# Choosing the first expert from half of the tokens and computing its first tile while routing ends

## The chip, the cores and the metric

The kernel runs on one core of a Trainium2 chip. The time is the device time of one launch in microseconds (us). TensorE is written PE in the profile, VectorE DVE, ScalarE ACT, GpSimd POOL and SyncE SP; a q behind a name is that engine's instruction queue. PE has its own weight loads, written PEld. The comparison is between the kernel before and the kernel after one change, on the same kind of chip.

## The reference, cut to what matters

```python
# 4 batches, 8 heads, 768 tokens, head size 48: 3072 tokens of 384 values
state = zeros; for t in range(768):                 # linear attention with decay w and bonus u
    y[t]  = r[t] @ (state + (u * k[t]) (x) v[t])
    state = w * state + k[t] (x) v[t]
# mixture of experts: each token goes to one of 8 experts
logits = x @ w_gate; e = argmax(logits); gate = softmax(logits)[e]
out[token] = gate * (relu(x[token] @ w1[e]) @ w2[e])     # 384 -> 1024 -> 384
# dense layer: 384 -> 2048 -> 384 with ELU between
return elu(x @ w_in) @ w_out
```

All of it is float32. The kernel splits each operand into a high and a low part and forms three products, so each product stands three times in the profile.

## The kernel before, in words

Attention works in 24 chunks of 128 tokens (`n` = 0 to 23, six per batch, `batch(b, ...)` on each engine). After each batch of chunks the tokens are routed: DVE's `choose` makes a one-hot row per token, PE's `ranks` counts how many earlier tokens went to the same expert, DVE's `place` turns that into a row of the DRAM buffer `x_sorted`, and POOL's `scatter_x` writes each chunk's tokens there by an indirect DMA. Each expert owns a region of `x_sorted`. The last two chunks are routed as a group of their own, behind the attention.

Beside the attention the weights of the first two experts are fetched and split in 24 pieces, one per chunk: SP's `raw_piece` (L404) loads a piece, ACT's `expert_highs` (L1029) makes the high part, POOL's `first_experts` (L549) the low part. They are experts 0 and 1, which are turns 0 and 1. Two places for weights exist, turn t uses place t mod 2.

Behind the last chunk the order is this. PE routes the last chunks, counts tokens per expert, and runs 34 matmuls on the identity (`WARM`, L1361). DVE reads the counts (`n_e`, L833), computes for each expert the row at which its tokens end (`fill_row`, L834), then, in a chain of small dependent instructions (`rlink`), the row of each tile of 128 tokens (`tile_row`), the turn and weight place of each tile (`tile_turn`, `tile_slot`), and what other engines need later. Because an expert's last tile is only partly full, 128 rows of zeros are written behind each expert's tokens: SP issues four of these fills (L427) and ACT four (L1103). Each needs one load of a register from memory (L426, L1102). ACT waits for all scatters and one fill, and loads the first tile (`load_x(0, 0)`, L1091); it loads the second when all fills have landed.

There are 31 tiles (`SLOT_TILES`). For tile i, PE transposes it (`x_pose`, L1370), multiplies with w1 (`up`, L1375 to L1377), transposes the result (`h_pose`, L1400) and multiplies with w2 (`down`, the same lines, called one tile later). In program order PE does up(i), x_pose(i+1), down(i-1), h_pose(i). `up` and `down` begin by loading two registers (L1380, L1381). ACT loads tile i+2 in iteration i (`next_x`, L1097), but tiles 2 and 3 are loaded in the opening. From turn 2 on POOL splits an expert's weights (`expert_split`) once the expert two turns earlier is finished; SP brings them in as four DMAs of 768 KB (`load_raw`, L437). The first of these, `load_raw(2)`, waits until tile 1 has landed (`xg_in[1]`).

SP issues its instructions in program order, so a DMA behind a wait or behind fills waits with them. The same holds for ACT's loads, which stand in one stream with its activations.

Of the kernel before, what the change touches and what calls it, by code (L numbers as in the profile page):

```python
# [29 lines left out]
P = 128  # L30
# [26 lines left out]
WARM = 34  # L57
# [22 lines left out]
def build(nc, rT, kT, vT, kn, vn, wcol, ucol, w_gate, w12, w_in, w_out, out):  # L80
    ctx = ExitStack()
    with ctx:
# [16 lines left out]
        tile_row = keep("tile_row", [P, NI], I32)  # L99
        fill_row = keep("fill_row", [P, E], I32)  # L100
# [28 lines left out]
        maskf = at("maskf", [P, C], F32)  # L129
        r_in = two(at, "r_in", [P, G, C])  # L130
        k_in = two(at, "k_in", [P, G, C])
# [20 lines left out]
        pos_i = [at(f"pos_i{i}", [P, NC], I32) for i in range(3)]  # L152
# [4 lines left out]
        att_end = at_end()  # L157

# [25 lines left out]
        below = rt("below", [P, E, E], F32)  # L184
# [4 lines left out]
        active = rt("active", [P, E], F32)  # L189
        turn_e = rt("turn_e", [P, E], F32)  # L190
        who_f = rt("who_f", [P, E], F32)
# [49 lines left out]
        rev_e = view(7, E, NC * E + 2 * NC)  # L241
        ps_x = view(6, G * (2 * DH + E)).rearrange("p (g d) -> p g d", g=G)


        class s:
# [22 lines left out]
            tables_ready = sem("tables_ready")  # L268
            table_T = sem("table_T")
# [28 lines left out]
            counted = sem("counted")  # L298
            route = sem("route")
            fill_rows_ok = sem("fill_rows_ok")  # L300
            fill_in = sem("fill_in")
            fills_in = sem("fills_in")
# [42 lines left out]
            raw0_in = [sem("raw0_in0"), sem("raw0_in1")]  # L345
# [6 lines left out]
        def piece(t, b, c, kind):  # L352

            flat = t[:, :, :, :, :].rearrange("p s a h f -> p (s a) h f")
            return flat[:, bass.ds(b, 1), kind, PIECE * c:PIECE * c + PIECE].rearrange("p o f -> p (o f)")
# [5 lines left out]
        def _(sp):  # L361
# [37 lines left out]
            def raw_piece(b, c, fresh):  # L399

                n = NC * b + c
                if not fresh:
                    sp.wait_ge(s.split_lo, n - 1)
                sp.dma_start(piece(w_raw0, b, c, 1),  # L404
                             w12[bass.ds(n, 1), :, :].rearrange("o p f -> p (o f)")).then_inc(s.raw0_in[c % 2], 16)

            def batch(b, fresh, last):

                for c in range(NC):
                    n = NC * b + c  # L410
                    if not (last and c == NC - 1):
                        load_rk(n + 1, (c + 1) % 2, fresh and c == 0)
                    if not (fresh and c == 0):
                        load_v(n, c % 2, fresh and c < 2)
                    raw_piece(b, c, fresh and c < 2)
# [3 lines left out]
            batch(0, True, False)  # L419
            with sp.Fori(1, B - 1) as b:  # L420
                batch(b, False, False)
            batch(B - 1, False, True)

            def fill(e, done):

                row = sp.value_load(fill_row[0:1, e:e + 1], min_val=0, max_val=(E + 1) * REG - P)  # L426
                sp.dma_start(x_sorted[bass.ds(row, P), :], zeros[:, :]).then_inc(done, 16)  # L427

            def load_raw(turn, fresh):
                e = turn if fresh else sp.value_load(turn_expert[0:1, bass.ds(turn, 1)], min_val=0, max_val=E - 1)  # L430
# [17 lines left out]
            sp.wait_ge(s.placed, 3)  # L448
# [24 lines left out]
        def _(pool):  # L473
# [24 lines left out]
            def routing_tables():  # L498
# [3 lines left out]
                pool.memset(below[:, :, :], 1.0).then_inc(s.ident_ok, 1)  # L502
# [86 lines left out]
            for b in range(B):  # L589
                batch(b, b == 0, b == B - 1)  # L590
                if b == 0:
                    routing_tables()
# [423 lines left out]
        def _(act):  # L1016
# [89 lines left out]
            for e in range(E // 2, E):  # L1106
                fill(e)
# [445 lines left out]
```

## Time and profile before

| | us |
|---|---|
| median of 3 runs | 893.02 (891.3 to 894.51) |
| profiled execution, device time | 892.58 |
| profiled execution, span | 890.9 |
| PE busy | 859.4 (96% of the span) |
| DVE, ACT, POOL busy | 408.4, 246.9, 401.1 |

The span goes from the first to the last instruction of one execution; 1.68 us of that execution's time lie outside it. The page gives busy times, and the chain that ended last says which engine the end waited for. The attention ends near 151 us, the tiles run from 170 to 475 us, the dense layer to the end. Times in the rows are us from the start of the span.

### The profile page before, as it was taken

The page shows a single profiled execution, that of the slowest core. Times are in us where ns is not written, and L with a number is a line of the kernel's source. Part 1 is how long each engine was busy: PE and PEld are TensorE (multiplying, and loading weights), DVE is VectorE, ACT ScalarE, POOL GpSimd, SP SyncE. Part 2 cuts the span into 40 slices and gives each one's busy share as a digit, 9 for nine tenths or more (in the row PEclk, how much of TensorE's full clock was granted, in tenths as well). Part 3 has the DMA queues.
Part 4 walks back from the last instruction along what each step waited for, and adds up shares of the span by engine and source line. Part 5 has one row for each costly group of instructions (what it writes and reads, how often), then busy time and mean ns, then how long its engine had stood idle before and what let it go on. Part 6 is the DMA issues. An engine that isn't in the chain of part 4 may idle for free.

```text
span 890.9 us, 17035 instructions
## 1 busy us (share of the span) xinstructions
PE 859.4 (96%) x5339; PEld 780.2 (88%) x5339; DVE 408.4 (46%) x822; ACT 246.9 (28%) x513; POOL 401.1 (45%) x287
## 2 busy tenths in 40 slices
PE   6999998899999999999999999999999999999996
PEld 5988987788998998998988999999899998999995
DVE  7888886525543535444335553333333332233221
ACT  3333332122221221221223433332223232332231
POOL 7787885026753736446201333423422532423424
PEclk9999999899999999999999999999999999999999
DMA  6988993523544333255111000100100100000000
GB/s 183 240 234 248 251 264 131 180 105 126 177 155 139 116 107 137 91 185 188 42 54 54 18 19 1 54 19 1 46 27 0 44 27 0 35 0 0 36 2 36
DMA packets 48992, 83.98 MB, mean 94 GB/s; under 512 B 6816, under 2 KB 27040, under 8 KB 48544
## 3 DMA queue, kind: packets, MB, share of 16 engines
q1 hardware_dynamic: 35232, 59.80, 22.4%
q10 hardware_dynamic: 10624, 13.83, 4.7%
q0 software_dynamic: 3072, 9.46, 2.9%
q8 instruction: 43, 0.70, 0.3%
q14 instruction: 21, 0.17, 0.1%
HBM read 65.92 MB, written 17.15 MB: 93 GB/s over the span
## 4 chain that ended last, share of the span: by engine, by line
PE 80%; issue 11%; POOL 3%; DVE 2%; DMA 2%; SPq 1%; POOLq 0%; another core or an unknown queue 0%; ACT 0%; DVEq 0%; ACTq 0%
PE bank L1375 10%; PE bank L1377 10%; PE bank L1376 10%; PE bank L1453 5%; PE bank L1454 5%; PE bank L1455 5%; PE bank L1472 5%; PE bank L1473 5%; PE bank L1474 5%; PE bank L1400 3%; PE bank L1253 3%; PE bank L1298 2%; PE bank L1312 2%; PE bank L1287 2%; PE bank L1264 2%
## 5 line engine op out<-in xcount | busy, mean ns | idle before, releaser
L632 POOL TENSOR_TENSOR glo<-gf,ghi 128x512 fp32r<-128x512 f32 x96 | 124.0, 1292 | 303.1 <-ACT ghi L1196 303.0
L980 DVE TENSOR_SCALAR he<-he 128x512 f32<-128x512 f32 x96 | 41.0, 427 | 240.1 <-ACT he L1214 240.0
L1214 ACT ACTIVATE he<-bank 128x512 f32<-128x512 f32 x96 | 57.4, 598 | 252.6 <-PE bank L1455 252.6
L1472 PE MATMUL bank<-wout_hi,ghi 128*128 128x384 f32 x376 | 126.5, 336 | 0.3 <-issue 0.3
L1473 PE MATMUL bank<-wout_lo,ghi 128*128 128x384 f32 x376 | 126.2, 336 | 0.0
L1474 PE MATMUL bank<-wout_hi,glo 128*128 128x384 f32 x376 | 126.2, 336 | 0.0
L1453 PE MATMUL bank<-x2hi,win_hi 128*128 128x512 f32 x288 | 115.0, 399 | 0.0
L1454 PE MATMUL bank<-x2lo,win_hi 128*128 128x512 f32 x288 | 113.5, 394 | 0.0
L1455 PE MATMUL bank<-x2hi,win_lo 128*128 128x512 f32 x288 | 113.3, 393 | 0.0
L1375 PE MATMUL bank<-w_sb,hThi 128*128 x248 | 85.7, 346 | 2.5 <-issue 2.5
L1377 PE MATMUL bank<-w_sb,hTlo 128*128 x248 | 83.2, 335 | 0.0
L1376 PE MATMUL bank<-w_sb,hThi 128*128 x248 | 83.1, 335 | 0.0
L1375 PE MATMUL bank<-w_sb,xhi 128*128 x186 | 76.2, 410 | 2.2 <-DVE xlo L869 1.5
L1472 PEld LDWEIGHTS bank<-wout_hi,ghi 128*128 128x128 f32 x376 | 70.6, 188 | 4.7 <-issue 0.7
L1473 PEld LDWEIGHTS bank<-wout_lo,ghi 128*128 128x128 f32 x376 | 70.6, 188 | 3.9
L1377 PE MATMUL bank<-w_sb,xlo 128*128 x186 | 73.7, 396 | 0.0
L1376 PE MATMUL bank<-w_sb,xhi 128*128 x186 | 73.0, 392 | 0.0
L1474 PEld LDWEIGHTS bank<-wout_hi,glo 128*128 128x128 f32 x376 | 70.6, 188 | 0.0
L984 DVE SCALAR_TENSOR_TENSOR gf<-bank,he 128x512 f32<-128x512 f32 x96 | 66.4, 692 | 3.7
L1455 PEld LDWEIGHTS bank<-x2hi,win_lo 128*128 128x128 f32 x288 | 54.1, 188 | 12.6
L1130 ACT ACTIVATE hThi<-bank 128x512 fp32r<-128x512 f32 x62 | 33.6, 595 | 106.1 <-PE bank L1400 106.1
L1453 PEld LDWEIGHTS bank<-x2hi,win_hi 128*128 128x128 f32 x288 | 54.2, 188 | 9.1 <-issue 0.4
(183 smaller groups left out, 1510.9 us busy)
## 6 DMA issues: line engine op xcount, KB each, us to landing
w_raw_up<-w SPq DMA_DIRECT2D x12, 768.0 KB, 6.0
w_raw_down<-w SPq DMA_DIRECT2D x12, 768.0 KB, 6.9
w_raw<-w SPq DMA_DIRECT2D x24, 256.0 KB
xg<-x_sorted ACTq DMA_DIRECT2D x31, 193.0 KB, 3.1
y_rows<-ye ACTq DMA_DIRECT2D x31, 192.5 KB, 2.6
k_in<-kT SPq DMA_DIRECT2D x48, 96.0 KB, 3.0
r_in<-rT SPq DMA_DIRECT2D x48, 96.0 KB, 3.1
kn_in<-kn SPq DMA_DIRECT2D x24, 192.0 KB
```

The source lines that it names most:

```text
L632: pool.tensor_tensor(glo[f % GS][:, :], gf[f % 2][:, :], ghi[f % GS][:, :].bitcast(F32), ALU.subtract).then_inc(s.g_lo, 1)
L984: dve.scalar_tensor_tensor(gf[f % 2][:, :], bank[1 + f % 2][:, :], 0.0, he[f % 2][:, :], ALU.max, ALU.add).then_inc(s.g_done, 1)
L1214: act.activation(he[f % 2][:, :], bank[1 + f % 2][:, :], ACT.Exp).then_inc(s.exp_done, 1)
L1375: pe.matmul(out, hi, w, start=first, stop=False)
L1376: pe.matmul(out, hi, w_low, start=False, stop=False)
L1377: return pe.matmul(out, lo, w, start=False, stop=last)
L1453: pe.matmul(bank[1 + f % 2][:, :], win_hi[:, k, cols], x2hi[par][:, k, :], start=(k == 0), stop=False)
L1454: pe.matmul(bank[1 + f % 2][:, :], win_hi[:, k, cols], x2lo[par][:, k, :], start=False, stop=False)
L1455: last = pe.matmul(bank[1 + f % 2][:, :], win_lo[:, k, cols], x2hi[par][:, k, :], start=False, stop=(k == KD - 1))
L1472: pe.matmul(to, ghi[f % GS][:, rows], wout_hi[:, f, :], start=(f == 0), stop=False)
L1473: pe.matmul(to, ghi[f % GS][:, rows], wout_lo[:, f, :], start=False, stop=False)
L1474: last = pe.matmul(to, glo[f % GS][:, rows], wout_hi[:, f, :], start=False, stop=(f == KF2 - 1))
```

## The change

Once the first twelve chunks are counted (chunk 12), DVE picks among experts 1 to 7 the one with most tokens so far (`pick_first`). It becomes turn 0, and the others keep their order behind it. If it has at least 128 tokens, its first tile is complete and certain; else expert 0's first tile is taken, at turn 1. The rest of the small arithmetic for this is spread over chunks 13 to 17 (`turns_a` to `turns_e`). The first twelve weight pieces are expert 0's and go to place 1, the last twelve are the picked expert's and go to place 0; nothing is loaded in chunks 12 and 13, the pieces behind come two steps later, and the last two are split behind the last chunk. SP's chunk loop is unrolled.

ACT loads the certain tile in chunk 22. PE transposes it ahead of the last `rows_logits`, and does its `up` (with the last `ranks` and the final counts inside, after six matmuls) and its `down` (with `x_pose(1)` inside) before it waits for the tile table. The 34 matmuls on the identity are gone. In the first iteration of the loop, now tile 1, no `down` stands. The eight fills are all SP's now, in turn order, each with two register loads, one of which gives the address of the other: turns 0 and 1 are waited for by tile 1's load, turn 2 by tile 2's, all by tile 3's. `load_raw(2)` no longer waits for a tile's landing, and stands behind the eight fills.

```diff
# SP
+                if n == FIRST + 2:                       # FIRST = 12
+                    sp.wait_ge(s.first_ok, 1)
+                    expert = sp.value_load(first_expert[0:1, 0:1], min_val=0, max_val=E - 1)
+                    raw_piece(FIRST, expert)
+                if n < FIRST:
+                    raw_piece(n, None)
+                elif n >= FIRST + 2:
+                    raw_piece(n - 1, expert)
+            raw_piece(NT - 1, expert)
-            def fill(e, done):
-                row = sp.value_load(fill_row[0:1, e:e + 1], min_val=0, max_val=(E + 1) * REG - P)
+            def fill(turn, done):
+                e = sp.value_load(turn_expert[0:1, turn:turn + 1], min_val=0, max_val=E - 1)
+                row = sp.value_load(fill_row[0:1, bass.ds(e, 1)], min_val=0, max_val=(E + 1) * REG - P)
                 sp.dma_start(x_sorted[bass.ds(row, P), :], zeros[:, :]).then_inc(done, 16)
+            sp.wait_ge(s.turns_ok, 1)
             sp.wait_ge(s.fill_rows_ok, 1)
-            fill(0, s.fill_in)
-            for e in range(1, E // 2):
-                fill(e, s.fills_in)
+            for turn in range(2):
+                fill(turn, s.fill_in)
+            fill(2, s.fill2_in)
+            for turn in range(3, E):
+                fill(turn, s.fills_in)
             for c in range(XT):
                 sp.wait_ge(s.x_out[c], 16 * B // 2)
-            sp.wait_ge(s.xg_in[1], 16)
             load_raw(2, True)
# POOL, behind the last chunk
+            for m in (NT - 2, NT - 1):
+                first_experts(m)
             for c in range(LAST, NC):
                 scatter_x(B - 1, c, B)
# DVE
+            def pick_first():
+                tlink(dve.tensor_reduce(most[:, :], counts[:, 1:E], AX.X, ALU.max))
+                tlink(dve.scalar_tensor_tensor(from_first[:, 1:E], counts[:, 1:E], most[:, 0:1], rev_in[:, 1:E], ALU.is_equal, ALU.mult))
+                tlink(dve.tensor_reduce(rev_best[:, :], from_first[:, 1:E], AX.X, ALU.max))
+                tlink(dve.tensor_scalar(first[:, :], rev_best[:, :], -1.0, float(E), ALU.mult, ALU.add))
+                dve.tensor_copy(first_expert[:, :], first[:, :]).then_inc(s.first_ok, 1)
...
                     x_columns(n, c % 2, fresh and c < 2)
+                    if n == FIRST:
+                        pick_first()
+                    if FIRST < n <= FIRST + 5:
+                        (turns_a, turns_b, turns_c, turns_d, turns_e)[n - FIRST - 1]()
...
+            v_x(0, xlo_first, xhi_first, True)
             logits(NT - 1, NC - 1)
             choose(NT - 1, LAST, NC - LAST, B)
             place(LAST, NC - LAST, B, B - 1, True)
# ACT
+            def load_first_x():
+                act.wait_ge(s.turns_ok, 1)
+                for c in range(FIRST):
+                    act.wait_ge(s.x_out[c], 16)
+                row = act.value_load(first_tile_row[0:1, 0:1], min_val=0, max_val=(E + 1) * REG - P)
+                act.dma_start(xg_first[:, :], x_sorted[bass.ds(row, P), :]).then_inc(s.xg_in[0], 16)
...
-            for e in range(E // 2, E):
-                fill(e)
+            act.wait_ge(s.up_done, 2)
+            act.activation(hs[0][:, 0:512], bank[1][:, :], ACT.Relu).then_inc(s.relu_a, 1)
+            act.activation(hs[0][:, 512:1024], bank[2][:, :], ACT.Relu).then_inc(s.relu_v, 1)
+            act.wait_ge(s.fill_rows_ok, 1)
+            a_hT(0, 0, True)
             for c in range(XT):
                 act.wait_ge(s.x_out[c], 16 * B // 2)
-            act.wait_ge(s.fill_in, 16)
-            load_x(0, 0)
             act.wait_ge(s.rows_ok, 1)
-            act.wait_ge(s.fills_in, 16 * (E - 1))
+            act.wait_ge(s.fill_in, 32)
             load_x(1, 1)
+            act.wait_ge(s.fill2_in, 16)
             next_x(2, 0)
+            a_x(1, xhi[1], True)
+            a_relu(1, 1, True)
+            a_x(2, xhi[0], False)
+            a_hT(1, 1, True)
+            act.wait_ge(s.fills_in, 16 * (E - 3))
             next_x(3, 1)
# PE
+                if group in (1, B):
+                    for m in range(1 + g):
+                        pe.matmul(counts, allb[:, :], hot[par][:, m, :], start=(m == 0), stop=(m == g))
...
-            for _ in range(WARM):
-                pe.matmul(bank[2][:, 0:P], ident[:, :], ident[:, :], start=True, stop=True)
+            def first_up():
+                sl = pe.value_load(first_slot[0:1, 0:1], min_val=0, max_val=1)
+                pe.wait_ge(s.split_lo, 3 * PIECES)
+                pe.wait_ge(s.xlo_done, 1)
+                for half in range(2):
+                    for k in range(KD):
+                        if half == 0 and k == KD - 1:
+                            ranks(NC - LAST, B)
...
             x_pose(0, 0, 0, True)
+            rows_logits(NT - 1, (NT - 1) % 2, False)
+            pe.wait_ge(s.turns_ok, 1)
+            first_up()
+            h_pose(0, 0, True)
+            first_down()                        # x_pose(1) before its last two k
             pe.wait_ge(s.placed, 1)
-            for i in range(SLOT_TILES - 1):
-                up(i, i % 2, i == 0)
+            for i in range(1, SLOT_TILES - 1):
+                up(i, i % 2, False)
                 x_pose(i + 1, (i + 1) % 2, (i + 1) // XG, False)
-                if i:
+                if i > 1:
-                    down(i - 1, (i - 1) % 2, i == 1)
+                    down(i - 1, (i - 1) % 2, False)
-                h_pose(i, i % 2, i == 0)
+                h_pose(i, i % 2, False)
```

## Rows read from the trace of the kernel before

**Rows 1.** The page: busy time by engine, and shares of the chain.

```profile
PE 859.4 (96%) x5339; PEld 780.2 (88%) x5339; DVE 408.4 (46%) x822; ACT 246.9 (28%) x513; POOL 401.1 (45%) x287
...
PE 80%; issue 11%; POOL 3%; DVE 2%; DMA 2%; SPq 1%; POOLq 0%; another core or an unknown queue 0%; ACT 0%; DVEq 0%; ACTq 0%
```

**Rows 2.** Timeline of PE in the attention (start us, us, what, [idle before <-releaser]).

```profile
86.78 1.16 PE L1253 MATMUL bank<-r_s,k_s 48*128 48x128 f32 x16
...
92.54 1.16 PE L1253 MATMUL bank<-r_s,k_s 48*128 48x128 f32 x16
...
120.31 0.18 PE L1324 MATMUL bank<-hot,ltri 128*128 128x48 bf16 x1 [0.67 <-DVE hot L761]
```

**Rows 3.** Timeline of DVE: three waits in the attention, then small instructions.

```profile
79.19 0.69 DVE L713 TENSOR_TENSOR own<-vT_in,bank 128x512 f32<-128x512 f32 x1 [0.18 <-PE bank L1264]
...
91.71 0.69 DVE L713 TENSOR_TENSOR own<-vT_in,bank 128x512 f32<-128x512 f32 x1 [0.65 <-PE bank L1264]
...
97.47 0.69 DVE L713 TENSOR_TENSOR own<-vT_in,bank 128x512 f32<-128x512 f32 x1 [0.79 <-PE bank L1264]
...
158.47 0.17 DVE L834 TENSOR_TENSOR fill_row<-n_e,first_row 128x8 int32<-128x8 f32 x1
...
171.19 0.17 DVE L907 TENSOR_TENSOR active<-active,iota_e 128x8 f32<-128x8 f32 x1
...
171.39 0.23 DVE L908 TENSOR_TENSOR prev<-prev,active 128x64 f32<-128x64 f32 x1
```

**Rows 4.** Chain that ended last, 148 to 200 us (start us, us, what).

```profile
151.08 2.04 another core or an unknown queue
...
160.63 4.69 DMA x_sorted<-xt,pos_i
...
165.50 2.70 DMA xg<-x_sorted
...
177.38 6.09 DMA xg<-x_sorted
...
183.52 0.55 PE bank L1370 x3
```

**Rows 5.** Timeline of SP's queue from 150 us on.

```profile
159.60 4.24 SPq L427 DMA_DIRECT2D x_sorted<-zeros  x4
...
172.04 0.94 SPq L437 DMA_DIRECT2D w_raw_up<-w  x2
```

**Rows 6.** Instructions of L426: durations ns min/median/max, first and last start.

```profile
L426 SPq TENSOR_LOAD <-fill_row x4: 270/374/612, 158.7 to 162.5; - x4
```

**Rows 7.** Timeline of PE in the tiles.

```profile
170.25 0.50 PE L1375 MATMUL bank<-w_sb,xhi 128*128 x1 [1.46 <-DVE xlo L869]
...
178.76 0.50 PE L1375 MATMUL bank<-w_sb,xhi 128*128 x1 [0.73 <-issue]
...
185.31 0.44 PE L1375 MATMUL bank<-w_sb,hThi 128*128 x1 [1.24 <-issue]
...
190.37 0.47 PE L1375 MATMUL bank<-w_sb,xhi 128*128 x1
...
199.87 0.47 PE L1375 MATMUL bank<-w_sb,xhi 128*128 x1
```

**Rows 8.** Windows: us, busy of PE, PEld, DVE, ACT, POOL; PEclk, DMA share, GB/s.

```profile
154.00:155.00 1.00, 1.00 (x7) 1.00 (x8) 0.00 (x0) 0.00 (x0) 0.00 (x0) 0.65 0.00 0
...
160.00:161.00 1.00, 1.00 (x7) 1.00 (x6) 0.90 (x4) 0.00 (x0) 0.69 (x2) 0.50 0.50 187
...
171.00:172.00 1.00, 1.00 (x4) 0.77 (x4) 0.86 (x7) 0.00 (x0) 0.00 (x0) 0.68 0.36 131
...
174.00:175.00 1.00, 1.00 (x4) 0.77 (x4) 0.00 (x0) 0.00 (x0) 0.00 (x0) 0.61 0.98 324
```

**Rows 9.** Timeline of POOL: first casts of turns 4 and 5.

```profile
252.14 2.77 POOL L539 CAST w_sb<-w_raw_up 128x3072 fp32r<-128x3072 f32 x1 [4.76 <-PE bank L1377]
...
290.39 2.76 POOL L539 CAST w_sb<-w_raw_up 128x3072 fp32r<-128x3072 f32 x1 [14.38 <-PE bank L1377]
```

More of the change, by code:

```diff
@@ L183, in build @@
         iota_i = rt("iota_i", [P, NI], F32)
-        below = rt("below", [P, E, E], F32)
+        iota_m1 = rt("iota_m1", [P, NI], F32)
+        is_first = rt("is_first", [P, E], F32)
+        from_first = rt("from_first", [P, E], F32)
+        to_first = rt("to_first", [P, E], F32)
+        turn_of = rt("turn_of", [P, E], F32)
+        ahead = rt("ahead", [P, E, E], F32)
+        gap = rt("gap", [P, E], F32)
+        most = rt("most", [P, 1], F32)
+        rev_best = rt("rev_best", [P, 1], F32)
+        first = rt("first", [P, 1], F32)
+        first_1 = rt("first_1", [P, 1], F32)
+        pull = rt("pull", [P, 1], F32)
+        pull_first = rt("pull_first", [P, E], F32)
+        first_base = rt("first_base", [P, 1], F32)
+        pulled_at = rt("pulled_at", [P, 1], F32)
+        index = rt("index", [P, NI], F32)
         n_e = rt("n_e", [P, E], F32)
@@ L344, in build @@
             xg_in = [sem(f"xg_in{i}") for i in range(XG)]
-            raw0_in = [sem("raw0_in0"), sem("raw0_in1")]
+            raw0_in = [sem(f"raw0_in{i}") for i in range(4)]
             w_raw_in = [sem("w_raw_up_in"), sem("w_raw_down_in")]
@@ L397, in load_v, with raw_piece @@
                 sp.dma_start(v_in[slot][:, :], vn[n]).then_inc(s.v_in_s[slot], 16)
[L399 to L415, printed above, removed]
+            def raw_piece(m, expert):
+                if m > 3:
+                    sp.wait_ge(s.split_lo, m - 3)
+                row = m if expert is None else expert * (2 * PIECES) + (m - FIRST)
+                sp.dma_start(piece(w_raw0, m, 1),
+                             w12[bass.ds(row, 1), :, :].rearrange("o p f -> p (o f)")).then_inc(s.raw0_in[m % 4], 16)
@@ L1352, in _ @@
                 batch(b, b == 0, b == B - 1)
-            rows_logits(NT - 1, (NT - 1) % 2, False)
-            ranks(NC - LAST, B)
-            for m in range(1 + NC - LAST):
-                last = pe.matmul(bank[4][:, 0:E], allb[:, :], hot[0][:, m, :], start=(m == 0), stop=(m == NC - LAST))
-            last.then_inc(s.counted, 1)
-            for _ in range(WARM):
-                pe.matmul(bank[2][:, 0:P], ident[:, :], ident[:, :], start=True, stop=True)
-            pe.sem_inc(s.up_done, 1)
-            pe.sem_inc(s.down_done, 1)
             def x_pose(i, slot, use, fresh):
@@ L1401, in h_pose, with first_down @@
                     last.then_inc(s.h_posed, 1)
+            def first_up():
[6 more added lines that the diff above has]
+                            ranks(NC - LAST, B)
+                        cols = slice(F1 * k + 512 * half, F1 * k + 512 * half + 512)
+                        w = [w_sb[:, bass.ds(sl, 1), 0, kind, cols].rearrange("p o f -> p (o f)") for kind in range(2)]
+                        last = three(bank[1 + half][:, :], xhi_first[:, k, :], xlo_first[:, k, :], w[0], w[1], k == 0, k == KD - 1)
+                last.then_inc(s.up_done, 1)
+            def first_down():
+                sl = pe.value_load(first_slot[0:1, 0:1], min_val=0, max_val=1)
+                pe.wait_ge(s.split_lo, 4 * PIECES)
+                pe.wait_ge(s.hTlo_done, 2)
+                for k in range(KF1):
+                    if k == KF1 - 2:
+                        x_pose(1, 1, 0, False)
+                    cols = slice(D * k, D * k + D)
+                    w = [w_sb[:, bass.ds(sl, 1), 1, kind, cols].rearrange("p o f -> p (o f)") for kind in range(2)]
+                    last = three(bank[5][:, 0:D], hThi[0][:, k, :], hTlo[0][:, k, :], w[0], w[1], k == 0, k == KF1 - 1)
+                last.then_inc(s.down_done, 1)
             def down(i, slot, fresh, rows_between=False):
```

254 lines of the change are left out of this document (145 added, 109 removed).

## The prediction

> **What bounds the kernel now.** I read the page first: the reader is to see that PE is busy for 96% of the span and makes 80% of the chain that ended last [rows 1]. In the attention PE goes from chunk to chunk without a gap, 5.76 us each (92.54 - 86.78), while DVE has small waits; PE waits itself only once in six chunks, 0.67 us, for the one-hot rows [rows 2, 3]. In the tiles PE has no gap either: tile 2's up starts at 190.37, tile 3's at 199.87, a period of 9.50 us [rows 7]. Between lies the hole that this change aims at. The chain from 151 to 184 us shows it: 2.04 us that the profile puts on an unknown queue, the landing of the last scatter (160.63 + 4.69 = 165.3), tile 0's load (2.70), and only at 170.25 the first matmul of a tile; then one more load that PE waits for, issued at 177.38 and 6.09 us long [rows 4, 7]. The 34 identity matmuls fill part of the hole with work of no value.
>
> Tile 3's up is the anchor: before at 199.87, and from there both kernels do the same tiles at the same period. So I work out when it starts after the change.
>
> **Whether the certain tile exists.** POOL begins turn 4's weights at 252.14 and turn 5's at 290.39; 38.25 us is four tiles, other turns have three or four. Such an expert has about 260 to 512 tokens, so after half of the chunks the largest of seven has at least some 130 to 256, almost surely 128 or more [rows 9, 7]. If not, expert 0's tile is taken at the same cost.
>
> **Attention.** Seven counting matmuls in chunk 12 stand in PE's order; of their form (128x8, bf16) they are shorter than the 0.18 of L1324, and pipelined I take 0.2 us for all [rows 2]. DVE gets five small instructions after chunk 12 and two to four in each of the next five chunks. Linked ones start 0.20 us apart (171.19 to 171.39) [rows 3], so pick_first is 1.0 us and the others 0.4 to 0.85 each, about 4.0 in all. DVE waits 0.65 us in chunk 13 and 0.79 later for PE [rows 3], and its products have about a microsecond more until PE asks; that hides all but turns_e, which stands ahead of the chunk whose one-hot rows PE waits for and where DVE's wait is only 0.18 [rows 2, 3]: 0.45 us. Sum +0.7; bounds 0 and 4.0 (all of it exposed). SP holds its next loads until pick_first is done, about 1.3 us; they are needed several us later. The weight pieces are as many as before.
>
> **End of the attention.** Two effects of opposite sign. The last ranks now stand behind six matmuls of first_up. Up with its x_pose takes 9.50 - 5.06 = 4.44 us (down and h_pose 190.37 - 185.31 = 5.06) [rows 7], so a matmul of up about 0.24. At full clock the six end about when the one-hot rows come; but the granted clock fell to 0.65 in 154 to 155 and was still 0.50 in 160 to 161 [rows 8], and at half of it they take 1.4 us more and the ranks come late. I take +1.0 (0.3 to 1.5). The 2.04 us on an unknown queue [rows 4] is a single event in DVE's straight-line stream; the stream is now longer, so it may fall elsewhere, where there is cover. I count half, -1.0 (bounds -2.0 and 0). With the attention's +0.7 the fill rows, ready before at 158.6 [rows 3], shift by +0.7.
>
> **The fills.** Before, SP issued four in 4.24 us from 159.60, ACT four beside it [rows 5]; starts are 1.30 us apart, of which the register load alone is 0.27 to 0.61 [rows 6]. Now each fill has two loads, the second waiting for the first. A load with its checks is about 0.55 us when quick, so a fill takes 1.85 (bounds 1.75 and 2.4). First fill 159.60 + 0.7 + 0.65 = 160.95, eighth 7 x 1.85 later, 173.9; its issue, five waits and turn 2's register load are 1.4 us. So the first of turn 2's four weight DMAs starts at 175.3, against 172.04 [rows 5].
>
> **Tile 0 and tile 1.** First_up, two ReLUs, h_pose and first_down have room from 156 to about 168 even at a part of the clock. Tile 1's load waits for the scatters and two fills: scatter issue moves about 0.7, the DMA queues are less full now that fills are 1.85 us apart, so it is issued near 166 and lands at 168.6 (2.70) [rows 4]. Up(1) needs about 2.6 us behind that (x_pose, the last six matmuls, two register loads), so 171.2 as against up(0) at 170.25. Up(0) to up(1) was 8.5 us [rows 7], with about 1.4 lost to the low clock in 171 to 175 [rows 8]; I take 7.3, so up(2) starts at 178.5 and ends at 182.7. Tile 2's load comes early enough.
>
> **What is late next.** In the next iteration PE needs tile 3 at 182.7. Its load is issued by ACT behind h_pose(1) and behind the landing of all fills (eighth fill 173.9 + 2.5 + 0.7 = 177.1 at the earliest), in effect near 178.5. That is always after the four weight DMAs of 3 MB have been handed out. Before, the load issued 5.3 us behind the first of them landed at 183.5, 11.4 us after it, although the same kind of load takes 2.7 us on quiet queues [rows 4, 5]. So tile 3 lands at 175.3 + 11.4 = 186.7: PE stands for 4 us. Transposes and register loads follow, 183.5 to 185.31 before, 1.8 us [rows 4, 7]: down(1) starts at 188.5. Down and h_pose are 5.06. A pause of such length has brought the clock down each time: after the one that ended at 170.25 the windows show 0.68 and 0.61 at its ends, with two windows of 0.50 between, 1.7 us lost [rows 8]; I add 1.6. Tile 3's up starts at 195.2, 4.7 us before the 199.87 of now.
>
> Sum: the profiled execution of 892.58 (span 890.9 and 1.68 around it) becomes 887.9; the median shown is 893.02, 0.4 higher, so the time is 888.3. I say 888.2. The terms that carry it: one tile's period off the stage behind the hole (9.5) and the tighter opening (about 2.3), less 7.1 given back at tile 3.
>
> Here a rule of the Trainium skill speaks the other way. The page "DMA: Bandwidth & Descriptors", section "Queues, rings and completion order", says that each DMA engine takes turns between its queues packet by packet; by that a small load in ACT's queue would overtake SP's weights in progress. By the rule the wait at tile 3 would be gone and the sum would be rival A's. The trace does not bear it out: 6.09 us in place of 2.70.
>
> **Rivals.**
> A. Tile 3 is not held by the weights. Then up(3) = 178.5 + 9.5 = 188.0, 11.9 us ahead: 881.1. For it: the load is small and in another engine's queue, and comes early in the transfer rather than in its middle. Against it: the 6.09 us [rows 4]. The Trainium skill's packet rule, named above, is for it.
> B. DVE's additions aren't hidden. All 4.0 us on the path instead of 0.45: 891.7. For it: DVE's waits are under 0.8 us a chunk. Against: its results aren't asked for at once.
> C. The slower one: the clock. In the opening PE has four pauses (behind the attention, for the ReLUs and low parts, for tile 1, for tile 3). If the low clock stays from 154 until down(1), tile 0's and 1's and 2's up and two downs run at half speed: 4.44 x 3 + 5.06 x 2 = 23.4 us of work cost as much again, of which 4 us lie before tile 1 lands and 4 under the wait for tile 3: 15.4 on the path, less 1.6 counted already. 888.2 + 13.8 = 902.0. It is slower than before from about 5 us more of low clock than I count. Against it: the clock came back each time within about 4 us of dense work [rows 8].
> D. That it does not do what it says (no certain tile) is excluded above; the fallback costs the same.
>
> **Chances.** Forecast 0.68, with its own range 885 to 891; A 0.12; B 0.14; C 0.06. About 0.3% (2.7 us) is what a measurement of this kernel tells from no change. The forecast case is faster by more than that (under 890.3) in most of it, 0.60 of its 0.68; with A that is 0.72. The rest of the forecast and nearly all of B are within 0.3%: 0.21. C, and a small rest of B, are slower: 0.07. For the range: below 882 lies most of A, and above 893.5 lies C with a part of B, together under 0.2. The fill's bounds of 1.75 and 2.4 move the result by -0.7 and +3.9, the attention's and the unknown queue's lie within it as well. Range 882 to 893.5.
>
> **What would show it.** Right: eight fills of SP some 1.85 us apart; weight DMAs of turn 2 near 175; a wait of PE for `xg` before x_pose(3) of some 4 us near 183 to 187; a PE period in the attention of 5.76 us with at most 0.7 us more in all; tile 3's up near 195. Wrong: tile 3's load landing in under 4 us (then A), chunks 12 to 17 longer (B), PEclk at 0.50 over many us (C), or fills so far apart that the weights of turn 2 become late.

## The result, and the profile after

| | us |
|---|---|
| before, median of 13 runs | 891.24 (889.77 to 894.51) |
| after, median of 13 runs | 888.61 (887.12 to 890.54) |
| ratio | 0.9969 [0.9959, 0.9978] |
| after, profiled execution (span) | 887.12 (885.4), the fastest of its 13 |
| after, a second profiled execution (e11 below) | 889.11 (887.4) |

The change makes the kernel faster by 0.31%, 2.6 to 2.8 us. The time forecast, 888.2, is what came; the gain forecast was 4.8 us against a median that 13 runs put 1.8 lower. The page of the kernel after, busy time and the chain that ended last, answers to [rows 1]: PE still carries the end, and the waits are a few us between.

```profile
PE 853.1 (96%) x5278; PEld 772.2 (87%) x5278; DVE 411.7 (47%) x842; ACT 246.8 (28%) x514; POOL 399.3 (45%) x286
PE 79%; issue 11%; DVE 4%; POOL 3%; DMA 1%; SPq 1%; POOLq 0%; ACT 0%; ACTq 0%; DVEq 0%
```

**Attention.** The timeline of PE in the kernel after, chunks 15 to 19 (start, busy, line and operation, in brackets the idle time before it and its releaser). In this stretch [rows 2] have one wait, of 0.67 us, for the one-hot rows; here are four:

```profile
104.03 1.08 PE L1393 MATMUL bank<-am,v_in 128*48 128x128 f32 x16 [0.65 <-DVE am L743]
112.29 1.13 PE L1382 MATMUL bank<-r_s,state 128*128 128x128 f32 x8 [0.31 <-DVE xT L770]
115.94 1.08 PE L1393 MATMUL bank<-am,v_in 128*48 128x128 f32 x16 [0.73 <-DVE am L743]
123.04 0.18 PE L1422 MATMUL bank<-hot,ltri 128*128 128x48 bf16 x1 [1.27 <-DVE hot L798]
```

From chunk 11's first matmul to chunk 23's it was 70.55 us before and is 73.07: 2.5 us more. DVE is behind it, and not by the number of its instructions. Its timeline shows, of the added `turns_b` and of the fill rows:

```profile
99.29 0.55 DVE L847 SCALAR_TENSOR_TENSOR from_first<-is_first,first,from_first 128x8 f32<-128x8 f32 x1
99.87 1.20 DVE L848 SCALAR_TENSOR_TENSOR turn_of<-iota_e,from_first 128x8 f32<-128x8 f32 x1
101.11 0.23 DVE L849 TENSOR_TENSOR ahead<-turn_of 128x64 f32<-128x64 f32 x1
158.96 0.94 DVE L972 TENSOR_TENSOR fill_row<-n_e,first_row 128x8 int32<-128x8 f32 x1
```

and POOL's timeline at the same places:

```profile
98.55 1.26 POOL L558 TENSOR_TENSOR rk<-r_in,k_in 128x512 f32<-128x512 f32 x1
99.78 1.27 POOL L583 TENSOR_TENSOR w_sb<-w_raw,w_sb 128x512 fp32r<-128x512 f32 x1
157.33 2.54 POOL L583 TENSOR_TENSOR w_sb<-w_raw,w_sb 128x512 fp32r<-128x512 f32 x2 [1.87 <-ACT w_sb L1121]
```

Compare the ends. L847 ends at 99.84 and POOL's L558 at 99.81; L848 ends at 101.07 and POOL's L583 at 101.05; the fill rows end at 159.90 and POOL's pair at 159.87. The same fill row took 0.17 us before [rows 3]. These DVE instructions of 8 elements, with all their tensors in SBUF and started while POOL ran, end when POOL's instruction ends.

**The opening.** PE's timeline of the kernel after, first matmul of each block: up(0), h_pose(0), down(0), x_pose(1), up(1), up(2), x_pose(3), down(1), up(3). They answer to [rows 7].

```profile
155.92 0.49 PE L1462 MATMUL bank<-w_sb,xhi_first 128*128 x1 [0.28 <-issue]
161.28 1.15 PE L1487 MATMUL bank<-ident,hs 128*128 128x128 f32 x8 [0.69 <-ACT hs L1228]
165.30 0.68 PE L1462 MATMUL bank<-w_sb,hThi 128*128 x1 [2.87 <-DVE hTlo L938]
171.18 0.49 PE L1457 MATMUL bank<-ident,xg 128*128 128x128 f32 x3
173.01 0.49 PE L1462 MATMUL bank<-w_sb,xhi 128*128 x1 [0.26 <-issue]
179.90 0.50 PE L1462 MATMUL bank<-w_sb,xhi 128*128 x1 [0.75 <-issue]
185.99 0.55 PE L1457 MATMUL bank<-ident,xg 128*128 128x128 f32 x3 [1.70 <-DMA xg<-x_sorted]
187.61 0.43 PE L1462 MATMUL bank<-w_sb,hThi 128*128 x1 [1.07 <-issue]
194.22 0.47 PE L1462 MATMUL bank<-w_sb,xhi 128*128 x1
```

Up(3) starts at 194.22 instead of 199.87 and the rest takes 691.2 us, as before (691.0): the span's 5.5 us lie ahead of it. SP's and ACT's queues, and the chain's piece for tile 3's load, answer to [rows 4, 5]:

```profile
161.36 13.58 SPq L463 DMA_DIRECT2D x_sorted<-zeros  x8
176.40 1.02 SPq L473 DMA_DIRECT2D w_raw_up<-w  x2
177.62 1.25 SPq L473 DMA_DIRECT2D w_raw_down<-w  x2
```
```profile
166.18 2.47 ACTq L1199 DMA_DIRECT2D xg<-x_sorted  x2
180.00 0.34 ACTq L1199 DMA_DIRECT2D xg<-x_sorted  x1
```
```profile
180.00 5.95 DMA xg<-x_sorted
```

Tile 3's load was issued 3.6 us behind the first weight DMA and landed 5.95 us later, while the windows show 394 GB/s from 180 to 184. The windows of the kernel after (busy us of PE, PEld, DVE, ACT, POOL with their instructions, granted clock, DMA share, GB/s) also give the clock, beside [rows 8]:

```profile
165.00:168.00 3.00, 2.70 (x8) 2.71 (x9) 1.97 (x9) 0.00 (x0) 0.00 (x0) 0.50 0.38 103
168.00:171.00 3.00, 3.00 (x11) 3.00 (x11) 0.00 (x0) 0.00 (x0) 0.00 (x0) 0.50 0.70 229
180.00:184.00 4.00, 4.00 (x18) 3.21 (x18) 0.74 (x3) 0.00 (x0) 0.00 (x0) 1.00 1.06 394
188.00:192.00 4.00, 4.00 (x16) 4.00 (x15) 0.00 (x0) 0.00 (x0) 0.00 (x0) 0.57 0.04 14
```

It is 1.2 GHz (0.50) in nearly all of first_down, behind the 2.87 us in which PE waits for the low part, and again in down(1), behind the wait for tile 3. From 154 to 164 it was 2.4 GHz. The wait for the low part comes from DVE's order: `hTlo` stands behind the arithmetic of the tile table, which goes on from the fill rows at 158.96 to 163.7, so it begins only at 163.75, though h_pose(0) was done at 162.43 (DVE's timeline):

```profile
163.75 1.28 DVE L938 TENSOR_TENSOR hTlo<-bank,hThi 128x512 fp32r<-128x512 f32 x2
```

### The profile page after: what moved, and what is told of

It is laid out like the page before. It is cut to its first block, busy times and chain, and to the rows that moved or that the text cites. A ratio compares the mean times of both kernels' runs of the same rounds, so it can differ in the third digit from the quotient of the medians.

```text
span 885.4 us, 16841 instructions
## 1 busy us (share of the span) xinstructions
PE 853.1 (96%) x5278; PEld 772.2 (87%) x5278; DVE 411.7 (47%) x842; ACT 246.8 (28%) x514; POOL 399.3 (45%) x286
## 4 chain that ended last, share of the span: by engine, by line
PE 79%; issue 11%; DVE 4%; POOL 3%; DMA 1%; SPq 1%; POOLq 0%; ACT 0%; ACTq 0%; DVEq 0%
PE bank L1462 10%; PE bank L1464 10%; PE bank L1463 10%; PE bank L1574 6%; PE bank L1576 6%; PE bank L1575 6%; PE bank L1593 5%; PE bank L1594 5%; PE bank L1595 5%; PE bank L1487 3%; PE bank L1393 2%; PE bank L1348 2%; PE bank L1382 2%; PE bank L1407 2%; POOL glo L669 2%
## 5 line engine op out<-in xcount | busy, mean ns | idle before, releaser
L1462 PE MATMUL bank<-w_sb,hThi 128*128 x248 | 87.8, 354 | 5.2 <-DVE hTlo L938 2.9
L1463 PE MATMUL bank<-w_sb,hThi 128*128 x248 | 84.9, 342 | 0.0
L1462 PE MATMUL bank<-w_sb,xhi 128*128 x180 | 73.1, 406 | 1.0 <-issue 1.0
L1464 PE MATMUL bank<-w_sb,xlo 128*128 x180 | 70.5, 392 | 0.0
L1463 PE MATMUL bank<-w_sb,xhi 128*128 x180 | 70.0, 389 | 0.0
```

What stands on the lines that cost most here:

```text
L1462: pe.matmul(out, hi, w, start=first, stop=False)
L1463: pe.matmul(out, hi, w_low, start=False, stop=False)
L1464: return pe.matmul(out, lo, w, start=False, stop=last)
```

## The experiments

Each starts from the kernel after unless its name or its text says otherwise. A ratio is to the kernel before as timed with that run: its median was 890.08 us for e1 to e4, 892.19 for e5 to e7 and 892.12 for e8 to e11, on three chips. A difference between chips is not in the intervals. Positions are given from the first matmul of chunk 23, since the attention's length differs. The theory was T1: tile 3's load is slowed by turn 2's weights, which gives back about 6 us; and T2: DVE's choice waits for POOL. Their numbers:

| kernel | time, us | ratio to before [95%] | head(11) to (23) | x_pose(1) | up(3) |
|---|---|---|---|---|---|
| before (profile shown) | | | 70.55 | | 54.27 |
| e0, before again | 891.67 (one) | | 70.41 | | 52.42 |
| after | 888.61 | 0.9969 [0.9959, 0.9978] | 73.07 | 22.97 | 46.01 |
| e11, the change again | 889.00 | 0.9963 [0.9951, 0.9974] | 72.91 | 22.62 | 47.94 |
| e1, tile 3 first | 881.05 | 0.9908 [0.9893, 0.9924] | 72.89 | 21.90 | 40.16 |
| e2, constant order | 886.91 | 0.9965 [0.9953, 0.9977] | 70.58 | 21.86 | 47.63 |
| e3, choice in PSUM | 885.93 | 0.9959 [0.9945, 0.9972] | 71.22 | 21.76 | 46.85 |
| e4, e1 and identity work | 881.04 | 0.9898 [0.9883, 0.9913] | 72.84 | 20.45 | 39.56 |
| e5, e1 and e3 and early registers | 879.05 | 0.9861 [0.9844, 0.9879] | 71.21 | 20.96 | 39.22 |
| e6, weights ahead of fills | 887.88 | 0.9956 [0.9943, 0.9970] | 73.18 | 21.86 | 47.44 |
| e7, e5 and identity work | 879.76 | 0.9865 [0.9846, 0.9883] | 71.20 | 20.38 | 39.57 |
| e8, e5, less of it | 879.58 | 0.9861 [0.9845, 0.9878] | 71.22 | 20.22 | 39.73 |
| e9, fills in expert order | 887.88 | 0.9947 [0.9929, 0.9966] | 72.91 | 26.13 | 46.67 |
| e10, before, tile 2 first | 889.55 | 0.9970 [0.9956, 0.9983] | 70.42 | | 51.09 |

**e0_before_again.** No edit: is the 2.04 us wait of [rows 4] part of the kernel?

> The kernel before, unchanged, profiled once more. Its first profile had 2.04 us behind the attention that went to an unknown queue, and its execution was 1.3 us over the median. Theory (that wait is a chance event of some executions, so most of the pair of profiles' difference that exceeds the medians' 2.6 us is this): no such wait, the first tile matmul 22.6 us after the last chunk's first matmul instead of 24.65, device time near 890. Rival (it belongs to the kernel before and the change removes it by moving the code): it is there again, 2 us long at the same instruction.

It isn't. PE's timeline of this execution has tile 0's and tile 2's transposes as the profile shown had them; the wait on an unknown queue is absent, and the ranks, the fills (157.97, 11.45 us behind chunk 23's head against 14.00) and up(0) (23.20 against 24.65) come earlier:

```profile
167.72 0.55 PE L1370 MATMUL bank<-ident,xg 128*128 128x128 f32 x3 [2.73 <-DMA xg<-x_sorted]
182.72 0.55 PE L1370 MATMUL bank<-ident,xg 128*128 128x128 f32 x3 [0.33 <-DMA xg<-x_sorted]
```

So about 1.5 to 1.9 us of the shown profile were an event of that execution; comparing one profile with one profile overstates the change.

**e1_x3_first.** Turn 2's weights wait until tile 3's rows are there.

```diff
+            sp.wait_ge(s.xg_in[1], 32)
             load_raw(2, True)
```

> One wait is added to the changed kernel: SP issues the weight DMAs of turn 2 only when tile 3 has landed. Theory (tile 3's load is held behind the weights): PE's wait before x_pose(3) goes (186 - 184), and with it the register loads behind it and the low clock after it; down(1) starts near 184.6 instead of 187.6 and tile 3's up near 189.3 instead of 194.2; the time falls from 888.6 to about 884, ratio to before 0.992. Rival (the load is slow for another reason, or the lateness moves to turn 2's weights, which now come 7 us later): tile 3's up at 193 or later, or a new PE wait before tile 4 to 7, and a ratio near 0.997 as for the change itself.

The load goes out at 178.42, and the weights follow once it is in (SP's queue, then PE's timeline):

```profile
160.82 13.52 SPq L463 DMA_DIRECT2D x_sorted<-zeros  x8
181.66 1.02 SPq L473 DMA_DIRECT2D w_raw_up<-w  x2
```
```profile
182.54 0.49 PE L1458 MATMUL bank<-ident,xg 128*128 128x128 f32 x3
182.79 0.42 PE L1463 MATMUL bank<-w_sb,hThi 128*128 x1
```

No bracket stands behind either: PE doesn't wait, and the matmuls behind run at 2.4 GHz (down(1) with h_pose to up: 5.04 us, 6.61 in the kernel after). Up(3) comes 5.85 us sooner behind chunk 23, and what follows takes 691.2 us again: the weights, 5.3 us later, are not missed. Tile 3's load takes about 2.6 us now (median of the two loads in the DMA view from 170 to 190 us) instead of 5.95. The time is 881.05, where 884 was expected, and the ratio's interval does not touch that of the kernel after: 5.4 us by the ratios. T1 is shown. Of the 5.85 us, 1.1 are a shorter low clock in first_down, the rest the wait with its lost start (3.2) and the clock behind it (1.6). Against e11, the other profiled execution of the kernel after, it is 7.8 us.

**e2_fixed_turns.** The choice of the first expert and all of `pick_first` and `turns_a` to `turns_e` are left out; POOL writes the constants that they would give for this input.

```diff
-                    if n == FIRST: pick_first()
-                    if FIRST < n <= FIRST + 5: (turns_a, ...)[n - FIRST - 1]()
+                if b == 1: fixed_turns(3)        # POOL memsets of the same values
```

> Leaves out DVE's choice of the first expert: expert 3, which is what is chosen on these inputs, is written as a constant by POOL after chunk 11. The counting matmuls in chunk 12, SP's unrolled loop and the shifted weight pieces stay. Theory (the attention's loss of 2.6 us comes from DVE's additions): the last chunk's first matmul moves from 148.2 back to about 145.9, time 886.2, ratio 0.994. Rival (SP's held loads or the shifted weight pieces slow the attention): it stays near 148 and the ratio near 0.997.

The attention is as short as before (70.58, with the counting matmuls in it), which puts the 2.5 us on DVE's added work. The ratio, though, does not follow: 0.9965 against 0.9969, where 0.994 was expected. SP's queue, ACT's and PE's timelines:

```profile
174.75 1.02 SPq L473 DMA_DIRECT2D w_raw_up<-w  x2
```
```profile
177.29 0.34 ACTq L1175 DMA_DIRECT2D xg<-x_sorted  x1
```
```profile
185.11 0.90 PE L1433 MATMUL bank<-ident,xg 128*128 128x128 f32 x3 [3.58 <-DMA xg<-x_sorted]
```

Tile 3's load takes 7.8 us instead of 5.95; it now enters the transfer 2.5 us behind its start and not 3.6. PE waits 3.58 instead of 1.70, and down(1) behind the longer wait runs at the low clock for longer (6.66 us to h_pose against 5.82; 4.25 in e1). Tile 3's landing is 9.6 to 10.4 us behind the first weight DMA in all of after, e2, e3 and e11, so a load that is issued sooner behind this DMA does not land sooner. But the DMA itself comes 28.2 us behind chunk 23 in after and in e2 alike: a shorter attention moves the transfer and the landing with it, and the wait does not swallow it. Counted from chunk 23, up(3) of e2 (47.63) lies between the two executions of the kernel after, 46.01 in its fastest and 47.94 in e11. Set against e11, whose wait is more like e2's, the span is 2.1 us shorter (885.3 against 887.4), about the attention's gain; set against the fastest execution (885.4) it is not shorter, and the ratio shows no gain either. No run of the kernel after is on record for e2's chip, where the kernel before takes 890.08, 1.2 us less than beside the kernel after and 2.0 less than beside e11; whether that difference hides the gain stays open.

**e3_psum_turns.** The same choice, but each DVE instruction of it has at most one SBUF tensor with elements; intermediate values lie in a PSUM bank.

```diff
-                tlink(dve.scalar_tensor_tensor(turn_of[:, :], iota_e[:, :], 1.0, from_first[:, :], ...))
+                tlink(dve.scalar_tensor_tensor(p_turn, iota_e[:, :], 1.0, p_from, ...))
-            dve.tensor_tensor(fill_row[:, :], n_e[:, :], first_row[:, :], ALU.add)
+            dve.tensor_tensor(fill_row[:, :], counts, first_row[:, :], ALU.add)
```

> The same DVE arithmetic as in the changed kernel, with five instructions more, but each instruction has an operand in PSUM in place of two in SBUF or SBUF to SBUF; fill_row reads the counts in PSUM. Theory (a DVE instruction that only touches SBUF waits while POOL runs a tensor instruction): the long ones (1.20, 0.87, 0.55 and fill_row's 0.94 us) come down to 0.25 or less, the attention's loss goes from 2.6 to about 1.0 us although there are more instructions, fill rows are ready 0.75 us sooner; time 886.4, ratio 0.9945. Rival (the length comes from scalar operands or from the number of linked instructions): the same lengths as before, attention loss 3 us or more, ratio 0.998.

DVE's timeline, and POOL's beside it:

```profile
99.81 0.22 DVE L854 TENSOR_TENSOR ahead<-turn_of,bank 128x64 f32<-128x64 f32 x1
156.97 0.17 DVE L978 TENSOR_TENSOR fill_row<-bank,first_row 128x8 int32<-128x8 f32 x1
157.05 1.05 DVE L979 TENSOR_TENSOR more<-n_e,full_at 128x192 f32<-128x192 f32 x1
```
```profile
99.86 1.27 POOL L585 TENSOR_TENSOR w_sb<-w_raw,w_sb 128x512 fp32r<-128x512 f32 x1 [0.92 <-ACT w_sb L1127]
155.35 2.54 POOL L585 TENSOR_TENSOR w_sb<-w_raw,w_sb 128x512 fp32r<-128x512 f32 x2 [1.88 <-ACT w_sb L1127]
```

While POOL's pair runs (to 157.89), the fill row with a PSUM input takes 0.17 us; the next instruction, whose two inputs are still in SBUF, takes over the wait: 1.05 us where the same form takes 0.35 in the kernel after. No instruction of the choice takes over 0.23 us, and the attention's loss falls from 2.5 to 0.7 us. T2 is shown. The ratio (0.9959, where 0.9945 was expected) again shows less, with an interval that overlaps that of the kernel after; the span is 884.2, against 885.4 in the kernel after's fastest execution and 887.4 in e11. Tile 3's load, issued at 176.80, lands at 184.22.

The Trainium skill ("SBUF — State Buffer", section "SBUF: two separate sides") states that DVE and GpSimd share one pair of SBUF ports, that whoever starts first holds it for the whole instruction, and that a DVE instruction contends with two SBUF inputs, or in a mode that uses both ports. The traces agree in both directions: 1.20 us for 8 elements with two SBUF inputs, 0.17 with one of them in PSUM.

**e4_warm.** e1, and 14 identity matmuls in the pause ahead of first_down.

```diff
             h_pose(0, 0, True)
+            for _ in range(14):
+                pe.matmul(bank[5][:, 0:P], ident[:, :], ident[:, :], start=True, stop=True)
             first_down()
```

> e1_x3_first with 14 identity matmuls in PE's wait between h_pose(0) and first_down, where the granted clock fell to 0.50 in the changed kernel (165 to 171 us). Theory (the pause brings the clock down and first_down at half speed delays tile 1's transposes): PEclk 1.00 from 164 to 171, x_pose(1) at about 169.0 instead of 171.35, up(1) at 171 instead of 173; about 2 us less than e1_x3_first, 882, ratio 0.990. Rival (the clock falls at another place, or the scatters and tile 1's landing set the start anyway): within 0.5 us of e1_x3_first.

In the trace x_pose(1) comes 1.45 us sooner behind chunk 23 than in e1, up(1) 0.75 and up(3) 0.6; of that the times show nothing (881.04 against 881.05). The rival, within 0.5 us of e1, is what came.

**e5_preload.** e1 and e3 together, `more` with its PSUM input too, and SP loads the first three experts' numbers before it waits for the fill rows.

```diff
+            ahead_of = [who(turn) for turn in range(3)]
             sp.wait_ge(s.fill_rows_ok, 1)
-                fill(turn, s.fill_in)
+                fill(turn, s.fill_in, ahead_of[turn])
```

> Turn 2's weights behind tile 3's landing, the choice of the expert with PSUM operands (the table's first step too), and the register loads of the first three turns placed ahead of the wait for the fill rows. Theory (the sum of what was found: attention's loss 0.7 instead of 2.5, fill rows and table 0.7 sooner, the fills that tile 1 waits for another 1.2 us sooner): 3 to 4 us less than e1_x3_first, 877.5, ratio 0.986. Rival (tile 1 waits for the last scatter, or for the clock, so the earlier fills bring nothing): 2 us less, 879, ratio 0.988.

It has the lowest median, 879.05 (878.71 to 879.40), ratio 0.9861: by the ratio what the theory expected, by the time what its rival did. Its span is 877.0 against e1's 879.0. The attention is 1.7 us shorter and up(3) comes 0.9 sooner behind chunk 23, but chunk 11 starts 0.6 later.

**e6_raw_early.** The weights go the other way: ahead of the last five fills.

```diff
+            load_raw(2, True)
             for turn in range(3, E):
                 fill(turn, s.fills_in)
-            load_raw(2, True)
```

> The changed kernel with turn 2's weight DMAs between the third and the fourth fill, so near 168 us instead of 176. Theory (what costs is only that tile 3's load falls into the weights' transfer): tile 3 lands in time, tile 2's load gets the weights instead but has more room, fills 3 to 7 land near 180; up(3) at about 190, time 882 to 884, ratio 0.992. Rival (whichever load comes beside the weights stalls PE): tile 1 or tile 2 lands late by 4 us or more, ratio 0.996 or above.

The weights have landed before tile 3's load goes out, and yet PE waits (SP's queue, ACT's timeline, PE's timeline, and the chain's piece for the eighth fill):

```profile
167.42 1.01 SPq L473 DMA_DIRECT2D w_raw_up<-w  x2
171.66 7.88 SPq L463 DMA_DIRECT2D x_sorted<-zeros  x5
```
```profile
184.50 0.34 ACTq L1199 DMA_DIRECT2D xg<-x_sorted  x1
```
```profile
187.01 0.90 PE L1457 MATMUL bank<-ident,xg 128*128 128x128 f32 x3 [3.23 <-DMA xg<-x_sorted]
```
```profile
179.20 4.52 DMA x_sorted<-zeros
```

Now the load takes only 2.5 us, but goes out at 184.50, behind the last fill. That fill is issued 4.6 us later than in the kernel after, and it meets the weights itself: 4.52 us to its landing, where it was 2.0. The forecast of 0.992 failed, and so did its rival: neither tile 1 nor tile 2 landed late. Tile 3 needs both, all fills landed and free queues, and of the three orders tried only fills, tile 3, weights gives it both.

**e7_preload_warm, e8_best.** e5 with 14 identity matmuls, and with 8 of them and tile 1's two register loads placed inside first_down.

> e5_preload with the 14 identity matmuls before first_down. Now that tile 1 lands earlier, the speed of first_down counts for more. Theory: PEclk stays at 1.00 and it gains 1 to 2 us over e5_preload, 876, ratio 0.9845. Rival (the register loads and the wait for tile 1 set the start of up(1) in either case, as e4_warm against e1_x3_first showed): within 0.6 us of e5_preload.

> e5_preload with 8 identity matmuls (14 were 0.9 us too long for the wait they fill) and with tile 1's two register loads ahead of x_pose(1). Theory (behind x_pose(1) two register loads of 0.65 us each set the start of up(1), and the low clock sets x_pose(1)): x_pose(1) 19.8 us and up(1) 21.8 us after the last chunk's first matmul, instead of 21.0 and 22.8 in e5_preload; 1 us less than it, 878, ratio 0.985. Rival (tile 1's low part, not the register loads, holds up(1), and the landing of tile 1 holds x_pose(1)): no difference from e5_preload.

Neither differs from e5 (0.9865 and 0.9861). In e7 the 14 matmuls, 3.05 us long, delay down(0) by 0.9 us and give it back as clock: up(1) is 22.8 us behind chunk 23 in both. In e8 x_pose(3) comes 0.7 us sooner than in e5, but PE then stands 0.94 us in "issue" ahead of down(1), and up(3) is 0.5 later.

**e9_expert_order.** e1 with the fills in expert order: one register load each, but tile 1's load waits for all eight.

```diff
-                e = sp.value_load(turn_expert[...]); row = sp.value_load(fill_row[0:1, bass.ds(e, 1)])
+                row = sp.value_load(fill_row[0:1, turn:turn + 1])
-            act.wait_ge(s.fill_in, 32)
+            act.wait_ge(s.fill_in, 16 * E)
```

> e1_x3_first with the turn order of the fills undone: SP issues all eight in the order of experts, each with one register load, and tile 1's load waits for all of them. Theory (what the eight in a row cost is only when they are waited for): fills 1.25 us apart instead of 1.93, the last at 9.0 us after the first; tile 1's load goes out 4.5 us later than in e1_x3_first, up(1) and up(3) 4 us later, ratio 0.995. Rival (the row of eight itself costs, by its two register loads each): equal to or faster than e1_x3_first, 0.991.

The fills are 1.1 to 1.4 us apart instead of 1.9 (SP's queue), but tile 1's load is issued at 171.72, where e1 has 165.64, and PE waits for it:

```profile
160.63 8.62 SPq L462 DMA_DIRECT2D x_sorted<-zeros  x8
```
```profile
174.25 0.48 PE L1452 MATMUL bank<-ident,xg 128*128 128x128 f32 x1 [4.09 <-DMA xg<-x_sorted]
```

The ratio is 0.0039 above e1's, 3.5 us; the spans of the two traces are 7.0 apart and up(3) behind chunk 23 is 6.5 (their runs were on different chips). The size is open between these; the direction is not. Turn order is worth its second register load.

**e10_before_x2_first.** The kernel before, with one wait changed: turn 2's weights wait for tile 2 instead of tile 1.

```diff
-            sp.wait_ge(s.xg_in[1], 16)
+            sp.wait_ge(s.xg_in[0], 32)
```

> The kernel before with one edit: turn 2's weight DMAs wait for tile 2's landing in place of tile 1's. Theory (the same collision cost the kernel before too, so only the rest of e1_x3_first's gain needs the certain tile): the load of 6.1 us becomes 2.5, x_pose(2) no longer waits, down(0) starts 1.6 to 2 us sooner, ratio 0.998. Rival: the weights are then too late, or nothing changes.

0.9970 [0.9956, 0.9983]: one number gives the kernel before what the whole change gives it. PE's timeline at tile 2: no wait for the load, where e0 has one of 0.33, and down(1) 0.25 us behind the transposes, where in e0 it is 1.67 (182.72 to 184.39):

```profile
182.34 0.49 PE L1370 MATMUL bank<-ident,xg 128*128 128x128 f32 x3
182.59 0.42 PE L1375 MATMUL bank<-w_sb,hThi 128*128 x1
```

From up(1) to up(2) it is 9.50 us, 11.42 in e0. The profiled execution is the slowest of the eight (891.13) and gives part of this back: up(1) is 0.6 us later behind chunk 23 than in e0, and behind up(3) it takes 692.2 us where e0 takes 691.1, with a stall of 0.66 at 269 that e0 lacks. Whether the held weights cause that stall is not shown.

**e11_changed_again.** No edit.

> The changed kernel once more, beside the others on this chip. Theory (tile 3's load behind the weights is the same in each execution): 6 us from issue to landing again, the attention 2.5 us longer than before, ratio 0.997. Rival: another order of the transfers, tile 3 landing in under 4 us, ratio 0.991.

889.00 on another chip, ratio 0.9963. Its profiled execution is 2 us longer than that of the kernel after shown above: tile 3 lands 10.25 us behind the first weight DMA instead of 9.6, PE waits 2.89 and down(1) takes 6.94 us to h_pose instead of 5.82. The attention and the opening are the same within 0.4 us, so this wait, with the clock behind it, is what differs between the two executions.

## Why the prediction was right, and which terms were off

The mechanism was right: the hole behind the attention shrinks by a tile's period, and the step "what is late next" takes most of it back at tile 3. That the time came within 0.4 us is partly luck, since errors of opposite sign met. The base was 1.8 us too high: from 891.24 the same terms give 886.4. Against that the attention cost 1.8 us more than forecast and first_down outran its room, while tile 3's landing and the ranks came out cheaper. Rival A, that load not held, was priced at 881.1 with up(3) at 188.0; when e1 makes it true it is 881.05 and 187.83. This agreement is partly luck too: A's price is 11.9 us below its base, and 881.05 is 9.0 below the 890.08 of its own chip. By its own steps:

| step | predicted | measured |
|---|---|---|
| attention | +0.7 | +2.5 |
| last ranks behind six matmuls of up | +1.0 | +0.4, against e0 |
| wait on an unknown queue | -1.0 | -2.04, and not due to the change |
| fills: first, apart, eighth | 160.95, 1.85, 173.9 | 161.36, 1.9, 174.61 |
| first weight DMA | 175.3 | 176.40 |
| tile 1 issued; up(1); up(2) | 166; 171.2; 178.5 | 166.18; 173.01; 179.90 |
| tile 3 issued; landed | 178.5; 186.7 | 180.00; 185.95 |
| down(1); up(3) | 188.5; 195.2 | 187.61; 194.22 |

- **Attention, the mis-sized term.** I counted DVE's instructions at 0.20 us and took their cover from DVE's waits. The price of one depends on POOL: up to 1.20 us. [rows 3] had the clean price only, since there POOL ran no tensor instruction. The sign named for rival B, longer chunks 12 to 17, did come in part: from chunk 15 on, where B charged the plain durations of all additions, 4.0 us. Its time, 891.7, did not. What the 2.5 us cost in the end is not settled: the spans of e2 and e3 against e11, and of e5 against e1, follow the attention; the ratios of e2 and e3 hardly do.
- **The clock.** I expected it low from 154, and gave first_down room until about 168 even at a part of the clock. It was full from 154 to 164: the 34 identity matmuls had gone, but PE had work to 160.4, with no wait over 0.5 us. Then come h_pose and the 2.87 us wait for `hTlo`, which the forecast had not, and six us at 0.50. So the room did not suffice: x_pose(1), inside first_down, came at 171.18, some 2.3 us behind tile 1's landing. It waited for PE and not, as forecast, for the tile, which explains up(1) 1.8 us late. From up(1) to up(2), in turn, it took 6.89 and not 7.3. Rival C, a lasting low clock, did not come; each loss is one block, in down(1) 1.6 us as I had put it, and 2.7 in e11.
- **The fills.** Against e0, without the chance wait, the first fill is 1.7 us later behind chunk 23: 0.50 for the second register load, 0.77 for the stretched fill row, 0.43 for the ranks. The forecast had the first and the last (0.65 and 1.0) and not the second, on top of a start that included half of the chance wait.
- **Tile 3's load.** I carried over the distance to the first weight DMA, 11.4 us; it was 9.6 to 10.4. It is right to count from the transfer's start, not from the load's issue: issued 3.6 us behind the start it took 5.95 us, 2.5 us behind it 7.8, with no weights under way 2.5.
- **The base.** The profile and median of three that I started from were on the high side (892.58 and 893.02 against 891.24). That is 1.8 of the 2.2 us by which the gain fell short: 4.8 were forecast and 2.6 to 2.8 came. Half of the chance wait should have been taken from the kernel before as well.

The Trainium skill's packet rule ("DMA: Bandwidth & Descriptors", section "Queues, rings and completion order"), which spoke for rival A, is borne out in part at most. Tile 3's 193 KB land while turn 2's down weights are still on their way (median 10 us from their issue near 178 to landing), so they don't wait for all 3 MB. But they take 5.95 to 7.8 us in the kernel after, e2, e3 and e11, against 2.6 in e1 and 2.5 in e6. The excess is 3.4 us or more, over half of the 6.2 by which up(3) came behind rival A's 188.0. The DMA view of the kernel after, 174 to 190 us (KB each, median us from issue to landing):

```profile
w_raw_down<-w SPq DMA_DIRECT2D x2, 768.0 KB, 10.0
xg<-x_sorted ACTq DMA_DIRECT2D x2, 193.0 KB, 6.7
```

## What to carry to other kernels

When a stage is shortened, look up which small load is issued next and which large prefetch it will meet; a wait on the prefetch until that load is in cost nothing in e1 and gave 5.4 us by the ratios, more than the whole change. And look again behind the fix: a load that waits for other DMAs, as tile 3's does for the fills, is late too when those meet the prefetch (e6). Price a small DVE instruction by what POOL does at that moment, and give it a PSUM operand where POOL is busy. Before a stall in a single profile is made a term of a sum, look at a second execution.

## What the runs showed of the hardware that I had not expected

- A DVE instruction with 8 elements took 0.17 to 1.20 us, as POOL's tensor instruction let it; with one input in PSUM it took 0.17 to 0.23 beside the same POOL work.
- An identity filler of 8 or 14 matmuls gained clock and no time: 0.9861, 0.9865 and 0.9861 for none, 14, and 8 with two register loads moved. In the traces the gain was paid back by the filler's own length or by the next start.
- The kernel before took 890.08 on one chip and 892.12 and 892.19 on two others, a difference as large as most effects tried here.
- The wait of 2.04 us on an unknown queue was in one of two profiled executions of the kernel before (e0 lacks it; so does e10, one wait away from it). What it is stays open.
